# Attention scores from 64-row matmuls, one head in each half of the partitions

**Profiler page.** The page is one execution under the profiler, slowest core; times in us unless marked ns, Lnnn a source line. Parts: engine busy times, 40 slices in busy tenths (PEclk is TensorE's granted clock), DMA queues, the critical chain, the costliest instruction groups (busy, mean ns, idle before and its releaser), DMA issues.

```text
span 876.7 us, 17715 instructions
## 1 busy us (share of the span) xinstructions
PE 851.6 (97%) x6432; PEld 836.9 (95%) x6432; DVE 470.0 (54%) x851; ACT 354.9 (40%) x876; POOL 478.6 (55%) x378
## 2 busy tenths in 40 slices
PE   3999999999999999999999999999999999999998
PEld 2777999999999999999999999999999999999998
DVE  6999457466664257545664156655555155423440
ACT  5786335434552235344553235444553233101221
POOL 4653357666664356666665356666665355533540
PEclk9899999999999999999999999999999999999999
DMA  9483543444344233444443324444442423322201
GB/s 261 133 229 117 170 109 111 133 118 123 103 113 132 88 96 101 123 124 124 123 124 109 106 85 124 123 124 124 118 116 89 126 84 84 98 72 84 73 1 55
DMA packets 56924, 99.81 MB, mean 114 GB/s; under 512 B 6656, under 2 KB 16896, under 8 KB 56832
## 3 DMA queue, kind: packets, MB, share of 16 engines
q1 hardware_dynamic: 54528, 93.87, 37.8%
q10 hardware_dynamic: 2304, 4.72, 1.5%
HBM read 91.75 MB, written 6.82 MB: 112 GB/s over the span
## 4 chain that ended last, share of the span: by engine, by line
PE 92%; DVE 3%; ACT 1%; DMA 1%; issue 1%; SPq 0%; POOL 0%; ACTq 0%; POOLq 0%
PE unit_ps L818 82%; PE o_ps L764 3%; PE unit_ps L779 2%; PE turn_ps L751 2%; PE score_ps L743 1%; PE score_ps L742 1%; DMA qk_raw<-attn_qk 1%; DVE w_lo L443 1%; ACT tmp L583 0%; DVE g_lo L527 0%; DVE w_hi L439 0%; ACT probs L607 0%; DVE probs L478 0%; DVE probs L462 0%; ACT qk_hi L583 0%
## 5 line engine op out<-in xcount | busy, mean ns | idle before, releaser
L372 POOL TENSOR_TENSOR w_lo<-w_raw,w_hi 128x512 fp32r<-128x512 f32 x218 | 316.3, 1460 | 243.4 <-DVE w_hi L450 243.4
L818 PE MATMUL unit_ps<-x_hi,w_hi 128*128 128x288 f32 x1024 | 220.7, 297 | 2.8 <-ACT tmp L583 2.8
L818 PE MATMUL unit_ps<-x_hi,w_lo 128*128 128x288 f32 x1024 | 219.3, 296 | 0.0
L818 PE MATMUL unit_ps<-x_lo,w_hi 128*128 128x288 f32 x1024 | 219.2, 296 | 0.0
L818 PEld LDWEIGHTS unit_ps<-x_hi,w_hi 128*128 128x128 f32 x1024 | 164.2, 189 | 3.3 <-issue 3.2
L818 PE MATMUL unit_ps<-g_hi,w_hi 128*128 128x288 f32 x768 | 165.8, 297 | 0.0
L818 PEld LDWEIGHTS unit_ps<-x_hi,w_lo 128*128 128x128 f32 x1024 | 164.9, 189 | 0.0
L818 PEld LDWEIGHTS unit_ps<-x_lo,w_hi 128*128 128x128 f32 x1024 | 164.8, 189 | 0.0
L818 PE MATMUL unit_ps<-g_hi,w_lo 128*128 128x288 f32 x768 | 164.4, 296 | 0.0
L818 PE MATMUL unit_ps<-g_lo,w_hi 128*128 128x288 f32 x768 | 164.4, 296 | 0.0
L450 DVE CAST w_hi<-w_raw 128x512 fp32r<-128x512 f32 x218 | 108.7, 511 | 40.1 <-PE unit_ps L818 35.6
(11 more groups left out here) (56 smaller groups left out, 989.6 us busy)
## 6 DMA issues: line engine op xcount, KB each, us to landing
w_raw<-w SPq DMA_DIRECT2D x80, 256.0 KB, 3.2
qk_raw<-attn_qk SPq DMA_DIRECT2D x96, 208.0 KB, 3.7
w_raw<-w_in SPq DMA_DIRECT2D x64, 256.0 KB, 2.7
w_raw<-w_out SPq DMA_DIRECT2D x64, 256.0 KB, 2.7
w_raw<-w_c SPq DMA_DIRECT2D x32, 256.0 KB, 3.0
v_raw<-attn_v SPq DMA_DIRECT2D x48, 128.0 KB, 3.5
out_t<-tmp ACTq DMA_DIRECT2D x16, 288.0 KB, 2.3
w_raw<-w_last SPq DMA_DIRECT2D x8, 256.0 KB, 5.9
```

Of the source, the lines that this page charges most:

```text
L372: pool.tensor_tensor(w_lo[:, slot, :], w_raw[:, raw_slot, :], w_hi[:, slot, :].bitcast(F32), ALU.subtract).then_inc(w_lo_made, 1)
L818: last = pe.matmul(unit_ps[u % 2][:, half, 0:HALF], w[:, s % RING, cols], m[:, k0 + k, half * HALF:(half + 1) * HALF], start=first and k = ...
```

**Timings so far.**

| | before |
|---|---|
| median of 3 runs | 879.77 us (879.29 to 880.45) |
| the profiled execution's own time, its span | 878.54 us, 876.7 us |
| PE busy | 851.6 us, 97% |
| DVE / ACT / POOL busy | 54% / 40% / 55% |
| chain that ended last: PE | 92% of the span, 82% in L818 |
| POOL k_lo L389 | 48 x 1380 ns |
| qk_raw loads | 96 of 208 KB, 3.7 us to landing |

**Task.**

```python
# q, k, v: (4, 8, 576, 64)
scores = scale * np.matmul(q, k.transpose(0, 1, 3, 2))
mask_plain = (rel >= 0) & (rel < 32)
mask_dil = (rel >= 0) & (rel < 32 * 4) & (rel % 4 == 0)
scores = np.where(mask_of_head, scores, -1e9)
attn = np.exp(scores - scores.max(-1))
attn = attn / (attn.sum(-1) + 1e-09)
x = np.matmul(attn, v)             # tokens x 512, 2304 tokens
h = x @ w_in                       # 512 -> 2048
x = np.maximum(0.01 * h, h) @ w_out
a = x @ w1; b = x @ w2             # 512 -> 1024
out = (a * b @ w3) @ w_last        # 1024 -> 1024 -> 512
```

**Modification.** Head e's q and k are loaded once, into partitions 64e to 64e+63, by two loads for each head (q and k), four in all, in place of two that hold both heads. ScalarE's rounding and GpSimd's subtraction cover 128 x 416 elements in one instruction each. The scores are three products (high x high, low x high, high x low) of 64-row operands, and the two heads alternate; each head has a bank of its own, and these two banks serve every group, so a group's scores wait until the group before is masked. The numbers multiplied by each other change in one respect: q_lo x k_lo is no longer added.

```diff
--- before.py
+++ after.py
@@ -167,10 +167,10 @@
         x1_lo = sb("x1_lo", [P, KD, S], F32R)
         tmp = sb("tmp", [P, TMP, S], F32)
 
-        qk_raw = sb("qk_raw", [P, ATTN_RAW, QCOLS + KCOLS], F32)
+        qk_raw = sb("qk_raw", [P, ATTN_RAW, SEG + SEGK], F32)
         v_raw = sb("v_raw", [TK, ATTN_RAW, 2 * P], F32)
-        qk_hi = sb("qk_hi", [P, 2, QCOLS + KCOLS], F32R)
-        k_lo = sb("k_lo", [P, 2, KCOLS], F32R)
+        qk_hi = sb("qk_hi", [P, 2, SEG + SEGK], F32R)
+        qk_lo = sb("qk_lo", [P, 2, SEG + SEGK], F32R)
         v_hi = sb("v_hi", [TK, 2, 2 * P], F32R)
         v_lo = sb("v_lo", [TK, 2, 2 * P], F32R)
         probs = sb("probs", [TQ, 2, 4, TK], F32)
@@ -181,7 +181,7 @@
         ident = sb("ident", [TQ, TQ], F32)
 
         unit_ps = [psum("unit_ps0", [P, 2, 512]), psum("unit_ps1", [P, 2, 512])]
-        score_ps = [psum("score_ps0", [P, 512]), psum("score_ps1", [P, 512])]
+        score_ps = psum("score_ps", [P, 2, 512])
         turn_ps = psum("turn_ps", [P, 512])
         o_ps = psum("o_ps", [P, 512])
 
@@ -193,7 +193,7 @@
         w_lo_made, block_used = sem("w_lo_made"), sem("block_used")
         m_hi_made, m_lo_made = sem("m_hi_made"), sem("m_lo_made")
         consts, late_consts = sem("consts"), sem("late_consts")
-        qk_hi_made, q_lo_made, k_lo_made = sem("qk_hi_made"), sem("q_lo_made"), sem("k_lo_made")
+        qk_hi_made, qk_lo_made = sem("qk_hi_made"), sem("qk_lo_made")
         v_hi_made, v_lo_made = sem("v_hi_made"), sem("v_lo_made")
         scored, masked, maxed, exped = sem("scored"), sem("masked"), sem("maxed"), sem("exped")
         inverted, normed, turned = sem("inverted"), sem("normed"), sem("turned")
@@ -267,12 +267,14 @@
             def load_qk(b, g):
 
                 if not at_start(b, g, ATTN_RAW):
-                    sp.wait_ge(q_lo_made, groups(b, g - ATTN_RAW))
-                    sp.wait_ge(k_lo_made, groups(b, g - ATTN_RAW))
+                    sp.wait_ge(qk_lo_made, groups(b, g - ATTN_RAW))
                 c, r, slot = g // SEGS, g % SEGS, g % ATTN_RAW
-                for half in range(2):
-                    sp.dma_start(qk_raw[64 * half:64 * half + 64, slot, :],
-                                 attn_qk[b, c, r]).then_inc(qk_landed[slot], 16)
+                for e in range(2):
+                    rows, k0 = slice(64 * e, 64 * e + 64), QCOLS + e * SEGK
+                    sp.dma_start(qk_raw[rows, slot, 0:SEG],
+                                 attn_qk[b, c, r][:, e * SEG:(e + 1) * SEG]).then_inc(qk_landed[slot], 16)
+                    sp.dma_start(qk_raw[rows, slot, SEG:],
+                                 attn_qk[b, c, r][:, k0:k0 + SEGK]).then_inc(qk_landed[slot], 16)
 
             def load_v(b, g):
                 if not at_start(b, g, ATTN_RAW):
@@ -377,23 +379,17 @@
                 pool.tensor_tensor(v_lo[:, g % 2, :], v_raw[:, g % ATTN_RAW, :], v_hi[:, g % 2, :].bitcast(F32),
                                    ALU.subtract).then_inc(v_lo_made, 1)
 
-            def low_q(b, g):
-                t = g % 2
-                pool.wait_ge(k_lo_made, groups(b, g))
-                pool.tensor_tensor(qk_hi[64:P, t, 0:QCOLS], qk_raw[64:P, g % ATTN_RAW, 0:QCOLS],
-                                   qk_hi[64:P, t, 0:QCOLS].bitcast(F32), ALU.subtract).then_inc(q_lo_made, 1)
-                pool.wait_ge(q_lo_made, groups(b, g))
-
-            def low_k(b, g):
+            def low_qk(b, g):
                 pool.wait_ge(qk_hi_made, groups(b, g))
-                pool.tensor_tensor(k_lo[:, g % 2, :], qk_raw[:, g % ATTN_RAW, QCOLS:],
-                                   qk_hi[:, g % 2, QCOLS:].bitcast(F32), ALU.subtract).then_inc(k_lo_made, 1)
+                if not at_start(b, g, 2):
+                    pool.wait_ge(scored, groups(b, g - 2))
+                pool.tensor_tensor(qk_lo[:, g % 2, :], qk_raw[:, g % ATTN_RAW, :],
+                                   qk_hi[:, g % 2, :].bitcast(F32), ALU.subtract).then_inc(qk_lo_made, 1)
 
             for i in range(-1, PRE_STEPS):
                 for kind, x in pre_items(i):
                     if kind == "qk":
-                        low_k(0, x)
-                        low_q(0, x)
+                        low_qk(0, x)
                 if 0 <= i < GROUPS:
                     low_v(0, i)
                 if i == 0:
@@ -404,8 +400,7 @@
             def batch(b, last):
                 for s in range(SLOTS):
                     for g in [] if last else groups_at(0, s + 2):
-                        low_k(b + 1, g)
-                        low_q(b + 1, g)
+                        low_qk(b + 1, g)
                         low_v(b + 1, g)
                     if not (last and s + LEAD >= SLOTS):
                         low_ring(high_blocks(b, s + LEAD), (s + LEAD) % RING, (s + LEAD) % RAW)
@@ -461,7 +456,7 @@
                     dve.wait_ge(turned, groups(b, g - 2))
                 dve.scalar_tensor_tensor(
                     out=probs[:, t].rearrange("p (e j) k -> p e (j k)", e=2),
-                    in0=score_ps[t][0:TQ, 0:4 * TK].rearrange("p (e k) -> p e k", e=2), scalar=SCALE,
+                    in0=score_ps[0:TQ, :, 0:2 * TK], scalar=SCALE,
                     in1=mask[:, first:first + 2].rearrange("p j k -> p (j k)").unsqueeze(1).to_broadcast(
                         [TQ, 2, 2 * TK]),
                     op0=ALU.mult, op1=ALU.add).then_inc(masked, 1)
@@ -588,7 +583,7 @@
             def high_qk(b, g):
                 t = g % 2
                 raw = g % ATTN_RAW
-                act.wait_ge(qk_landed[raw], 32 * (g // ATTN_RAW + 1) + 32 * (GROUPS // ATTN_RAW) * b)
+                act.wait_ge(qk_landed[raw], 64 * (g // ATTN_RAW + 1) + 64 * (GROUPS // ATTN_RAW) * b)
                 if not at_start(b, g, 2):
                     act.wait_ge(scored, groups(b, g - 2))
                 copy(qk_hi[:, t, :], qk_raw[:, raw, :]).then_inc(qk_hi_made, 1)
@@ -730,17 +725,17 @@
         def _(pe):
             def scores(b, g):
                 t = g % 2
-                pe.wait_ge(q_lo_made, groups(b, g))
-                pe.wait_ge(k_lo_made, groups(b, g))
-                if not at_start(b, g, 2):
-                    pe.wait_ge(masked, groups(b, g - 2))
+                pe.wait_ge(qk_lo_made, groups(b, g))
+                if not at_start(b, g, 1):
+                    pe.wait_ge(masked, groups(b, g - 1))
                 for j in range(2):
-                    for e in range(2):
-                        q = qk_hi[:, t, e * SEG + j * TQ:e * SEG + (j + 1) * TQ]
-                        k0 = e * SEGK + j * TQ
-                        dst = score_ps[t][0:TQ, (2 * e + j) * TK:(2 * e + j + 1) * TK]
-                        pe.matmul(dst, q, qk_hi[:, t, QCOLS + k0:QCOLS + k0 + TK], start=True, stop=False)
-                        last = pe.matmul(dst, q, k_lo[:, t, k0:k0 + TK], start=False, stop=True)
+                    terms = [(qk_hi, qk_hi), (qk_lo, qk_hi), (qk_hi, qk_lo)]
+                    for n, (q, k) in enumerate(terms):
+                        for e in range(2):
+                            rows, k0 = slice(64 * e, 64 * e + 64), SEG + j * TQ
+                            last = pe.matmul(score_ps[0:TQ, e, j * TK:(j + 1) * TK],
+                                             q[rows, t, j * TQ:(j + 1) * TQ], k[rows, t, k0:k0 + TK],
+                                             start=n == 0, stop=n == len(terms) - 1)
                 last.then_inc(scored, 1)
 
             def turn(b, g):
```

**Forecast.** The prediction took TensorE to bound the kernel from 100 us on, and a chain across DMA and engines before. 879.8 - 5.8 (score matmuls) - 2 (start) = 872.0 us, range 866 to 880.

**Effect.** About level: a run takes 0.2% less time than it did.

The changed kernel takes 877.66 us (median of 12 runs, 876.48 to 879.17) against 879.61 us (12 runs, 878.31 to 882.07): ratio 0.998, 95% interval 0.9972 to 0.9987. It is faster by about 2 us. The forecast was 872.0 us, 7.8 us less than before.

A forecast was written before the change was run, and what follows sets the result against it.

The forecast's parts named there:

- The two halves run side by side: Score matmuls: the two of a pair, on opposite row halves and different banks, overlap, so twelve matmuls cost six steps.
- A saving of 0.16 us a group: Score matmuls of 36 groups from 100 us on: 0.55 us in place of 0.71 us each, 5.8 us in all.
- A gain of 2 us in the start: First 95 us: halved bytes and ScalarE copy, and one GpSimd subtraction fewer, save 2 us in all.
- Nothing waits newly on the one score tile: Single score tile: it adds no wait, as the group before has long been masked.
- The way to the other side: Score matmuls: halves don't overlap, 1.02 us a group for 0.71, 11 us more less 2: 889 us; slower had chance 0.16.

**Why the prediction was wrong.**

The prediction added up two savings: 5.8 us in the score matmuls of 36 groups in the later part, and 2 us in the start, the part up to the first feed-forward matmul. It gave 872 us. The main cause of the outcome is that the first saving is a loss of 5.0 us: each switch between 128-row and 64-row matmuls costs more than the pairing saves. The measured 877.66 us lies within the stated range of 866 to 880 us only because the start gained more than was forecast. That is luck.

- **The two halves run side by side: right.** Pairs of 64-row matmuls follow each other every 0.085 us, as single ones did before. With the same twelve matmuls on all 128 rows a pair took 0.17 us and the kernel 886.05 us.
- **A saving of 0.16 us a group: the wrong step.** The prediction priced a group at six steps, 0.55 us for 0.71, and left out what stands at either end. Six steps alone would have saved 0.20 us. Measured, the transposes ahead grew from 0.28 to 0.43 us, the first pair took 0.13 us, the next block began 0.18 us behind the last pair, and its matmuls were 0.05 us longer. A group costs 0.14 us more, not 0.16 us less; over 36 groups the later part lost 5.0 us where 5.8 us were to be won. The cause is the switch between 128-row and 64-row matmuls: with all rows and the same instruction count, banks and waits the transposes went back to 0.28 us, and with one more entry and exit in 33 groups the kernel took 9.0 us more, 0.27 us a group. With the data loaded and rounded as before, and the 64-row matmuls kept, a group kept its longer form. The Trainium skill, TensorEngine Tiling (Array Packing), section "Key Properties", says that changing the tiling mode drains the engine, while changing only the tile does not. The trace agrees: there are no gaps inside a group, only at its ends.
- **A gain of 2 us in the start: mis-sized, and for the wrong reason.** It was 5.6 us in the profiled executions (first feed-forward matmul at 86.18 us, 91.75 before) and 6.9 us by the medians. The prediction counted the pieces that shrink on the chain. What mattered was what GpSimd's work does to VectorE, which fills most of the start: 76.8 us busy before, 70.0 us after, with the same 137 instructions. One GpSimd subtraction of 64x384 put back behind each of twelve groups, with loads and rounding still halved, brought VectorE to 76.4 us, that matmul to 91.9 us in the profiled execution, and the median to 882.73 us, 5.1 us above the changed kernel. Whether the remaining 2 us are a part for loads and rounding, which the prediction had counted, or chance stays open.
- **Half the clock: its part isn't shown.** Before, PE waited 4.7 us for the normalised probabilities from 17.8 to 22.5 us, and the granted clock then was 0.50 (1.2 GHz) from 24 to 28 us; after, PE waited 1.7 us there and the clock stayed at 1.00 (2.4 GHz). But in two runs that change only the later matmuls or their rows, the clock fell too, to 0.63 and 0.70 from 22 to 26 us, and the start still ended at 86.78 and 85.71 us.
- **Nothing waits newly on the one score tile: right.** In the changed kernel the profile shows no wait of PE for the masking in the start, and with the tile kept but full rows the gaps later went to zero.
- **The way to the other side** (no overlap, 889 us) did not come. The run with full rows shows its price, 886.05 us: its rest took 12.2 us more than before (883.9 - 86.78 = 797.12 us against 784.95), for the 11 us of that estimate, and its start gained 5.0 us, for 2.

So the kernel is 2 us faster: the start gives 5.6 to 6.9 us and the switches take 5.0 us. The profiles make that 0.6 us, the medians 2 us, and what lies between is the spread of single executions, in the start above all. The rest of four kernels with these score matmuls agrees within 0.3 us (789.70 to 789.99 us).

**What to carry to other kernels.**

Price a packed form of small matmuls with its two ends: here six pairs of short matmuls saved 0.20 us and each visit to 64-row form cost 0.34 us (0.27 us for one more visit). So it would pay only with more than eight to ten such pairs between switches, where six stood here (an estimate from 0.034 us saved a pair), or with its neighbours in the same form, which no run here shows. Before calling an engine's work off the path, look at what it slows: compare the mean time of the same instruction of VectorE with GpSimd busy and idle. A net near zero can hide two effects; divide the kernel at a landmark instruction and subtract in each part.

**What the runs showed of the hardware.**

- Entry to a 64-row stretch from 96-row transposes and exit to 128-row matmuls, at the full clock: 0.15 us longer transposes ahead, 0.05 us in the first pair, 0.09 us behind the last, 0.05 us in the next.
- GpSimd holds VectorE by kind of instruction. VectorE subtractions of two SBUF tensors took 848 ns on average with two GpSimd subtractions for q and k a group and 714 ns with one; reductions of one input took 682 ns in both kernels. With a GpSimd fill added in place of the second subtraction, a VectorE subtraction beside a fill took 0.69 us, as with GpSimd idle, while a cast took 1.56 us in place of 0.42. The Trainium skill, SBUF — State Buffer, section "Who interferes with whom", says that the two engines share a port pair, that a VectorE instruction with two SBUF inputs contends there with a GpSimd instruction that reads SBUF but not with one that only writes it, and that `tensor_scalar`, when it uses both of VectorE's port pairs, contends with GpSimd too. The trace agrees: the fill left the two-input subtractions alone, and it stood in the row of GpSimd work that held a 96x4 addition (a `tensor_scalar`) 3.12 us.
- That addition did not get its turn between three GpSimd instructions that followed each other without a gap. In another group of the same run an addition was let go after two of three, at 2.05 us. A short instruction of VectorE can thus cost as much as the whole unbroken GpSimd stretch beside it.
